# Scores of the third block in other banks, and another order of the first roundings, in an attention + two MLP kernel

## What was changed

- The scores of block 2 are written to the two `mm` banks. Blocks 0 and 1 keep their places, and from block 3 on the parity is turned round (block 3 in the place of block 0, block 4 in that of block 1, and so on). Blocks 0 to 2 wait for no mask, block 3 waits for mask 0, block 4 for mask 1, and from block 5 on the wait is as before. The first product with v waits for three masks.
- Row maximum, exponent and mask read the scores through the same helper.
- ScalarE: k and q of head 1 are rounded ahead of exponent 0, and q's scaling stands between exponents 0 and 1.
- GpSimd: the low part of head 1's k stands between thresholds 0 and 1.
- TensorE: eight transposes of the identity matrix, whose output is not used, stand behind the scores in slots 0 and 1.

```diff
--- before.py
+++ after.py
@@ -258,6 +258,13 @@
         pv_out, mix_out = mm[:, 0, :], mm[:, 1, :]
         turned_p = tr[:, :, :].rearrange("p a n -> p (a n)")[:, 0:WIDE]
         turned_inv = tr[0:SLOTS, 1, 2 * P:3 * P]
+
+        def score_place(g):
+
+            if g == 2:
+                return mm[:, :, 0:HALF]
+            return score[:, (g + (g > 2)) % 2, :, 0:HALF]
+
         y_bank = [score[:, 0, 0, :], score[:, 0, 1, :], score[:, 1, 0, :], score[:, 1, 1, :]]
         h_bank = [mm[:, 0, :], mm[:, 1, :], tr[:, 0, :], tr[:, 1, :]]
 
@@ -724,7 +731,8 @@
         def _(pe):
             def scores(g):
                 i, s = divmod(g, SLOTS)
-                wait(pe, mask_done, g - 1)
+                if g > 2:
+                    pe.wait_ge(mask_done, g - 2 if g < 5 else g - 1)
                 if g == 0:
                     pe.wait_ge(first_q_lo_done, 1)
                     pe.wait_ge(first_k_hi_done, 1)
@@ -744,7 +752,7 @@
                     for e, (side, col, k_part) in enumerate(parts):
                         if g == 0 and half == 0 and e == 1:
                             pe.wait_ge(first_k_lo_done, 1)
-                        m = pe.matmul(score[:, g % 2, half, 0:HALF], q_sp[:, col:col + P],
+                        m = pe.matmul(score_place(g)[:, half, :], q_sp[:, col:col + P],
                                       k_part[:, side, half * HALF:half * HALF + HALF],
                                       start=e == 0, stop=e == len(parts) - 1)
                 m.then_inc(scores_ready, 1)
@@ -764,6 +772,9 @@
 
             def prob_v(n, low):
                 k, side = n % 4, (n % 4) // 2
+                if n == 0 and not low:
+
+                    pe.wait_ge(mask_done, 3)
                 width = GROUP_COLS[k][1]
                 if not low:
                     pe.wait_ge(pt_hi_done, group_last(n) + 1)
@@ -889,6 +900,10 @@
             for g in range(END):
                 if g + 2 < G:
                     scores(g + 2)
+                if g < 2:
+
+                    for _ in range(8):
+                        pe.transpose(turned_p[:, 0:P], ident[:, :], ident[:, :])
                 if g % SLOTS == 1 and 0 < g // SLOTS <= PAIRS:
                     turn_inverse(g // SLOTS - 1)
                 if 0 <= g - 2 < G:
@@ -976,7 +991,7 @@
             def row_max(g):
                 r = g % RING
                 dve.wait_ge(scores_ready, g + 1)
-                dve.tensor_reduce(neg_max[:, r:r + 1], score[:, g % 2, :, 0:HALF], AX.XY, ALU.max,
+                dve.tensor_reduce(neg_max[:, r:r + 1], score_place(g), AX.XY, ALU.max,
                                   negate=True).then_inc(max_done, 1)
 
             def mask(g):
@@ -984,7 +999,7 @@
                 dve.wait_ge(exp_done, g + 1)
                 dve.wait_ge(thresh_done, g + 1)
                 p = prob[:, g % PROBS, 0:S].rearrange("p (a n) -> p a n", a=2)
-                dve.scalar_tensor_tensor(out=p, in0=score[:, g % 2, :, 0:HALF], scalar=thresh[:, r:r + 1], in1=p,
+                dve.scalar_tensor_tensor(out=p, in0=score_place(g), scalar=thresh[:, r:r + 1], in1=p,
                                          op0=ALU.is_ge, op1=ALU.mult, accum_out=total[:, g // SLOTS % 2, kind(g):kind(g) + 1]
                                          ).then_inc(mask_done, 1)
 
@@ -1290,7 +1305,7 @@
                 r = g % RING
                 act.wait_ge(max_done, g + 1)
                 wait(act, turned, g - PROBS + 1)
-                act.activation(prob[:, g % PROBS, 0:S].rearrange("p (a n) -> p a n", a=2), score[:, g % 2, :, 0:HALF],
+                act.activation(prob[:, g % PROBS, 0:S].rearrange("p (a n) -> p a n", a=2), score_place(g),
                                ACT.Exp, bias=neg_max[:, r:r + 1]).then_inc(exp_done, 1)
 
             def high_turned(x):
@@ -1444,11 +1459,11 @@
             act.activation(q_sp[:, rest], q_raw[:, 0, rest], ACT.Copy, scale=q_hi_scale[:, :]).then_inc(q_hi_done, 1)
             act.wait_ge(q_hi_done, 1)
             act.activation(q_raw[:, 0, rest], q_raw[:, 0, rest], ACT.Copy, scale=q_in_scale[:, :]).then_inc(q_scaled, 1)
-            exponent(0)
-            exponent(1)
             high_k(1)
             high_q(1)
+            exponent(0)
             scale_q(1)
+            exponent(1)
             for g in range(END):
                 i, s = divmod(g, SLOTS)
                 done = PIECE.get(g - 1)
@@ -1627,8 +1642,8 @@
             pool.wait_ge(q_scaled, 1)
             pool.tensor_tensor(q_sp[:, rest], q_raw[:, 0, rest], q_sp[:, rest], ALU.subtract).then_inc(q_lo_done, 1)
             threshold(0)
+            low_k(1)
             threshold(1)
-            low_k(1)
             low_q(1)
             for g in range(END):
                 i, s = divmod(g, SLOTS)
```

## The computation

```python
def attn(q, k, v, tau):                 # 4 batches x 8 heads, 576 tokens, head_dim 64, float32
    scores = matmul(q, k.transpose) / sqrt(64)
    thresh = max(scores, -1) - tau
    scores = where(scores >= thresh, scores, -1e9)
    attn = exp(scores - max(scores, -1))
    attn = attn / (sum(attn, -1) + 1e-09)
    return matmul(attn, v)

x = attn(...)                           # heads side by side: 2304 x 512
h = x @ w_in                            # 512 -> 2048
x = (h * clip(h + 3, 0, 6) / 6) @ w_out # 2048 -> 512
h = x @ w2_in
out = (h * sigmoid(1.702 * h)) @ w2_out
```

## The kernel as it stood

| | before |
|---|---|
| median of 3 (us) | 1087.51 (1087.25 to 1087.97) |
| profiled execution (us) | 1087.71 |
| span of its records (us) | 1085.9 |
| PE busy | 1054.3 us (97%) |
| VectorE / ScalarE / GpSimd busy | 74% / 55% / 43% |
| mean granted TensorE clock | 0.993 |

### One profiled run, no edit

One profiled execution on the slowest core, in us unless ns is written; L12 is line 12 of the kernel. 1 busy time (PEld: TensorE's weight loads), 2 busy tenths in 40 slices (PEclk: granted clock), 3 DMA queues, 4 the chain that ended last, 5 costly groups with the idle time before them and its releaser, 6 DMA issues.

```text
span 1085.9 us, 18118 instructions
## 1 busy us (share of the span) xinstructions
PE 1054.3 (97%) x6536; PEld 990.0 (91%) x6536; DVE 803.7 (74%) x1437; ACT 601.3 (55%) x1073; POOL 472.2 (43%) x557
## 2 busy tenths in 40 slices
PE   6888899999999999999999999999999999999998
PEld 5676799999999999999999999998898989898897
DVE  5989988787888888676775747887674798666561
ACT  5888886767777777644542516444351636334240
POOL 3566756555646464435451504155140507323050
PEclk8999999999999999999999999999999999999999
DMA  4446453536335452562224041432203043331302
GB/s 128 118 137 183 132 137 99 137 90 161 100 101 124 131 138 75 135 174 91 93 71 153 2 132 63 139 102 71 95 1 126 11 131 112 97 117 39 107 1 88
DMA packets 102824, 112.41 MB, mean 104 GB/s; under 512 B 28096, under 2 KB 81488, under 8 KB 102736
## 3 DMA queue, kind: packets, MB, share of 16 engines
q1 hardware_dynamic: 102432, 110.97, 35.5%
q10 hardware_dynamic: 304, 0.30, 0.1%
HBM read 78.12 MB, written 33.10 MB: 102 GB/s over the span
## 4 chain that ended last, share of the span: by engine, by line
PE 80%; DVE 11%; issue 4%; ACT 3%; DMA 2%; SPq 1%; POOL 1%; DVEq 0%; ACTq 0%
PE score L871 10%; PE score L831 10%; PE score L747 8%; PE mm L831 8%; PE mm L785 7%; PE mm L776 7%; PE tr L762 6%; PE mm L792 6%; PE tr L871 5%; PE tr L831 4%; PE score L869 3%; DVE prob L987 2%; PE score L792 2%; PE tr L869 2%; PE mm L869 2%
## 5 line engine op out<-in xcount | busy, mean ns | idle before, releaser
L1623 POOL TENSOR_TENSOR gd_lo<-act_ring,gd_hi 128x384 fp32r<-128x384 f32 x144 | 157.2, 1112 | 350.3 <-ACT gd_hi L1408 348.6
L1298 ACT ACTIVATE pt_hi<-tr 128x640 fp32r<-128x640 f32 x144 | 101.7, 706 | 95.5 <-PE tr L762 94.9
L1005 DVE TENSOR_TENSOR pt_lo<-tr,pt_hi 128x640 fp32r<-128x640 f32 x144 | 118.3, 822 | 11.0 <-ACT pt_hi L1298 9.9
L979 DVE TENSOR_REDUCE neg_max<-score 128x1 f32<-128x576 f32 x144 | 108.0, 751 | 22.2 <-PE score L747 18.6
L987 DVE SCALAR_TENSOR_TENSOR prob<-score,thresh,prob 128x576 f32<-128x576 f32 x144 | 116.3, 808 | 0.1
L1587 POOL TENSOR_SCALAR thresh<-neg_max,tau_abs 128x1 f32<-128x1 f32 x144 | 41.7, 290 | 171.2 <-DVE neg_max L979 170.8
L747 PE MATMUL score<-k_hi,q_sp 128*128 128x288 f32 x320 | 96.7, 318 | 17.0 <-DVE prob L987 16.4
L762 PE MATMUL tr<-ident,prob 128*128 128x128 f32 x720 | 105.3, 278 | 6.7 <-issue 4.4
L1293 ACT ACTIVATE prob<-score,neg_max 128x576 f32<-128x576 f32 x144 | 106.4, 739 | 7.6 <-DVE neg_max L979 7.3
L762 PEld LDWEIGHTS tr<-ident,prob 128*128 128x128 f32 x720 | 83.2, 142 | 17.5 <-issue 16.3
L747 PE MATMUL score<-k_lo,q_sp 128*128 128x288 f32 x320 | 90.8, 299 | 0.2 <-DVE k_lo L974 0.2
(11 more groups left out here) (195 smaller groups left out, 3143.7 us busy)
## 6 DMA issues: line engine op xcount, KB each, us to landing
pair_raw<-x_t_scratch SPq DMA_DIRECT2D x36, 384.0 KB, 3.9
q_raw<-in_qT SPq DMA_DIRECT2D x64, 144.0 KB, 2.8
k_raw<-in_kT SPq DMA_DIRECT2D x62, 144.0 KB, 2.9
raw_a<-in_w_out SPq DMA_DIRECT2D x48, 128.0 KB, 2.2
o_parts_scratch<-o_t SPq DMA_DIRECT2D x32, 160.0 KB, 1.8
x_t_scratch<-x_raw SPq DMA_DIRECT2D x8, 576.0 KB, 3.3
part_t_scratch<-y_out SPq DMA_DIRECT2D x8, 576.0 KB, 3.6
y_ring<-part_t_scratch SPq DMA_DIRECT2D x24, 192.0 KB, 2.6
```

Source lines behind the costliest of these rows:

```text
L979: dve.tensor_reduce(neg_max[:, r:r + 1], score[:, g % 2, :, 0:HALF], AX.XY, ALU.max, negate=True).then_inc(max_done, 1)
L1005: dve.tensor_tensor(pt_place(pt_lo, x), turned_place(x), pt_place(pt_hi, x), ALU.subtract).then_inc(pt_lo_done, 1)
L1298: act.activation(pt_place(pt_hi, x), turned_place(x), ACT.Copy).then_inc(pt_hi_done, 1)
L1623: pool.tensor_tensor(gd_lo[:, u, c, :], act_ring[:, g % 3, :], gd_hi[:, u, c, :], ALU.subtract).then_inc(g_lo_done, 1)
```

## On the chip

Run time stayed within half a per cent, down by 0.4%.

| | before | after |
|---|---|---|
| median (us) | 1087.22 (1084.92 to 1088.46, 14 runs) | 1082.82 (1079.51 to 1085.36, 14 runs) |
| ratio after / before | | 0.996, 95% interval 0.9952 to 0.9968 |
| profiled execution (us) | 1087.71 | 1082.1 |
| span (us) | 1085.9 | 1080.3 |
| mean granted clock | 0.993 | 0.998 |

What follows compares the result with a forecast made beforehand. The change was taken to act only on the first microseconds, where scores wait for masks; 3.3 us from the earlier start and 1.2 us from the clock, about 4.5 us together, gave 1083.1 us, range 1081.6 to 1085.2.

Steps and rivals of the forecast that it cites:

- block 2's scores, in the idle banks, follow block 1 at about 9.1 us: First microseconds, TensorE: block 2's scores go to idle banks and start at about 9.1 us instead of 11.17 behind mask 0.
- ScalarE has room for head 1's k and q ahead of exponent 0: ScalarE idled 1.64 us ahead of the exponents, so rounding head 1's k and q there delays exponent 0 hardly at all.
- GpSimd, with the low part of head 1's q, would then decide when block 4 starts: Ahead of block 4: GpSimd's threshold 0, k_lo, threshold 1 and q_lo end last, so block 4's scores can start at 13.1 us.
- The maximum of block 5: VectorE's row maximum of block 5 starts at about 16.8 us instead of 21.33, after mask 3 and block 5's scores.
- The split: Gain over the first blocks: 3.3 us from the earlier start and 1.2 us from the clock.
- The sum of 4.5 us: Total gain forecast over the first blocks, earlier start and clock together: about 4.5 us.
- The reason given for the high clock: Constant turns keep TensorE at work, so block 4's eight matmuls take about 1.1 us at the high clock, not 2.29.
- nothing behind would swallow the lead: After the first blocks: stages follow by waits and TensorE is busy 49.41 of 50 us from 150 us, leaving no slack.
- later gaps in the clock would move some tenths: Later in the kernel: a gap in which the clock falls may add or take some tenths of a microsecond.

## Afterwards

### Why the prediction was right

The main cause of the measured 4.4 us is that waits between the engines over the first blocks were taken away in the first 17 us, in two steps, the second of which gives nothing without the first, and that TensorE's clock stayed high (granted clock 1.00) over that stretch. The scores of block 4, the block with eight score matmuls, started at 12.88 us instead of 16.46 and took 1.31 us instead of 2.29, and the first pair of heads ended 4.95 us earlier. Three executions that all had the high clock through the first pair separate the parts, measured from mask 0 to the end of the pair: with the constant turns (the unused transposes) alone 24.04 us, with the idle banks as well 22.62, with banks and new order but no turns 21.06. So the banks are worth 1.42 us and the order 1.56 us at equal clock, 2.98 us together. The kernel before needed 26.50 us for the same work; 26.50 - 24.04 = 2.46 us of that was its low clock. The whole change in its profiled execution still had a low stretch at 18 us and needed 21.65 us, so it got back 2.46 - 0.59 = 1.87 us of clock: 2.98 + 1.87 = 4.85 us. These parts come from one execution of each kernel. The times of all runs bear out the banks (1085.44 us with the banks alone) and the order behind them (1082.72 us with the order added) clearly and the clock narrowly (the interval of the turns alone ends at 0.9999), but not the size of each to some tenths.

- That block 2's scores, in the idle banks, follow block 1 at about 9.1 us was right (8.95 us). Its maximum ran on VectorE at 10.93 us, straight behind mask 0, where VectorE had idled 0.89 us before.
- That ScalarE has room for head 1's k and q ahead of exponent 0 was right: the exponent started at 9.41 us, 9.52 before.
- That GpSimd, with the low part of head 1's q, would then decide when block 4 starts was right: the low part ended at 12.78 us and the scores started at 12.88, against 13.1 us forecast. With banks and turns but the old order the scores waited 1.69 us for GpSimd's low q and started at 14.54; with the new order but the old banks they waited for the mask and started at 16.27, and the kernel took 1087.11 us against 1087.51 us of the kernel before, ratio 0.9996 (0.9987 to 1.0006). The wait for the mask hides the wait for GpSimd, so the order is worth something only after the banks.
- The maximum of block 5 was forecast at 16.8 us and came at 16.60. The split was forecast as 3.3 us of start and 1.2 us of clock; at block 4 it measured 3.58 and 0.98 us (eight matmuls in 1.31 us, not 1.1). The sum of 4.5 us up to there measured 4.57 (maximum of block 4 at 14.22 instead of 18.79), and 4.73 at the maximum of block 5.
- The reason given for the high clock, that the constant turns keep TensorE at work, was the step that failed. Without the turns, and with all the rest, block 4 ran at the high clock too (1.30 us), the granted clock was 1.00 from 8 to 38 us, the kernel took 1082.72 us (4 runs) against 1082.82 with them, and its mean granted clock was 0.995 to 0.998 in those four runs, 0.994 to 0.998 with the turns and 0.989 to 0.995 before the change. On the kernel before, where TensorE idled longer between blocks, the turns did keep the clock up (granted clock 1.00 instead of 0.72 from 8 to 20 us; ratio 0.9986, 0.9972 to 0.9999). With the banks alone, and 2.57 us of idle time ahead of block 4, it ran at the low clock, 2.27 us. So inside the whole change the turns brought no gain that these runs show. What kept the clock up in their place is, as far as the runs tell, that TensorE idled less: 1.38 and 1.02 us ahead of blocks 3 and 4, against 1.92 us and twice 1.58 us ahead of blocks 2, 3 and 4 before. That it was the length of these gaps is argued from the traces and not varied by itself.
- That nothing behind would swallow the lead was nearly right. It was carried from 106 to 454 us unchanged (5.97 and 5.96 us). At the end of the attention 1.03 us went: GpSimd waited 9.90 us for the last transfer of reciprocal sums where it had waited 8.85, and TensorE idled 1.51 us instead of 0.48. Between 678 and 776 us, where the chain of the kernel before goes through a 6.55 us load of the next tiles, 0.7 us came back. The forecast named only the clock as what could move the rest; transfers, which scatter from one execution to the next, moved it as much.
- That later gaps in the clock would move some tenths was mis-sized: one low stretch of the kernel before at 77 us cost it 0.95 us. In the two profiled executions the three later steps (0.95 gained, 1.03 lost, 0.7 gained) took the lead from 4.95 to 5.63 us, while over all runs the medians are 4.4 us apart. That the forecast of 1083.1 us came within 0.3 us of the measured 1082.82 is therefore in part luck; what the traces bear out is the 4.5 us of the first blocks.

The Trainium skill ("TensorE: Matmul & The Clock Gate", Part 1) says that the monitor behind the clock runs free of the kernel's start, so that the same kernel sees its transitions in different places from run to run. The traces fit this, though there is one of each kernel: a low stretch came at 18 us with the whole change, at 49 and 73 us without its turns and at 77 us before, each of them in work that ran at the high clock in at least one other execution. And fourteen executions of the kernel after had mean granted clocks from 0.994 to 0.998.

### What to carry to other kernels

In a pipeline that is still filling, look for the storage that stands idle because its first user comes later, and give it to the early blocks; then follow the chain one wait further, since the next one (here a subtraction that takes 1.42 us on GpSimd and 0.75 us on VectorE, queued on GpSimd behind work that could wait) hides right behind the first and gives nothing if it is mended alone. Compare such parts only between executions with the same granted clock over the stretch, measured from a common event. Work added only to keep the clock up has to be tried once more after the gaps are gone; here it was no longer needed.

### What the runs showed of the hardware

- A stretch of low clock costs this stage about 1 us: the lead changed by 0.95 us where the kernel before had one at 77 us and by 0.99 us where the changed kernel without its turns had one at 49 us. The longest idle time of TensorE was 0.69 us between 60 and 77 us in the first, and 0.65 us between 40 and 49 us in the second. In the pipeline that is still filling, the low stretch at 18 us cost 0.59 us.
- The time from a small store to the load that reads it back scatters by more than a microsecond from one execution to the next: at the end of the attention the load of the reciprocal sums was issued between 4.83 us (turns alone) and 6.69 us (whole change) after the store in the seven traces, 5.57 us in the kernel before. So the last loads landed 4.9 us earlier with the whole change although their store was issued 5.95 us earlier.
